# Streaming the expert weights by chunks of 128 inner columns, in slots of 640 rows

## What was changed

The weights are no longer split ahead and stored. Each 128-column piece of W1 and 128-row piece of W2 is loaded once in the expert stage's order, split, and put into one of 14 entries of a ring in SBUF. The work goes by slots: four early tiles of expert 0 (512 rows), a slot of 128 rows for the rest of expert 0, and one slot of 640 rows for each other expert, with overflow slots under a condition. Inside a slot the work goes by 8 chunks: the up product has the weights stationary and the token rows moving (512, 128, or twice 320 columns), so that the hidden values come out already turned, and the down product of a chunk is accumulated in one bank for each tile of 128 rows. The dense stage is free of weight jobs until its last group. Output is zeroed, and the table's pads too, right after the attention.

```diff
+ET = 4
+ST = 5
+SR = ST * P
...
+ENTRIES = 14
...
-    split_dram = nc.dram_tensor("split_weights", (2, EJOBS, 2, P, JCOLS), F32, kind="Internal").ap()
...
+        def entry(k, c, m, l):
+
+            return We[:, (k * HC + c) % ENTRIES, m, l, :]
...
+        def tiles_below(k):
+
+            return ET if k < 0 else SMALL + 1 if k == 0 else ST * (k + 1)
+
+        def width(k):
+
+            return 512 if k < 0 else P if k == 0 else HALF
+
+        def halves(k):
+
+            return 1 if k <= 0 else 2
...
-                sp.dma_start(split_dram[m, at, 0].rearrange("p (c n) -> p c n", c=DC), high[buf].bitcast(F32)).then_inc(ej_stored[buf], 16)
-                sp.dma_start(split_dram[m, at, 1].rearrange("p (c n) -> p c n", c=DC), job_raw[buf]).then_inc(ej_stored[buf], 16)
...
+            def load_job(n, e):
+
+                after(sp, ej_low, n - RAW + 1)
+                c, m = n // 2 % HC, n % 2
+                if m == 0:
+                    sp.dma_start(raw[n % RAW][:].rearrange("p (k n) -> p k n", k=DC), e[0][c]).then_inc(ej_loaded[n % RAW], 16)
                 else:
-                    sp.wait_ge(ej_low, JOBS + b - 3)
-                src = w1_v[b // 2, b % 2] if b < LOADED // 2 else w2_v[(b - LOADED // 2) // 2, b % 2]
-                sp.dma_start(job_raw[buf], src.rearrange("p (c n) -> p c n", c=DC)).then_inc(ej_loaded[buf], 16)
-            for b in range(LOADED):
-                load_first(b)
-
-            jobs = W1COLS // JCOLS
-            pieces = [(m, l, job) for m in range(2) for job in range(0, jobs, 2) for l in range(2)]
-
-            def load_expert(e):
-
-                for n, (m, l, job) in enumerate(pieces):
-                    col = m * W1COLS + job * JCOLS
-                    dst = W[:, e % 2, l, col:col + 2 * JCOLS].bitcast(F32).rearrange("p (j n) -> p j n", j=2)
-                    if n > 1:
-                        sp.wait_ge(weights_loaded[n % 2], ((e - 1) * len(pieces) // 2 + n // 2) * 16)
-                    sp.dma_start(dst, split_dram[m, e * jobs + job:e * jobs + job + 2, l].rearrange("j p n -> p j n")).then_inc(weights_loaded[n % 2], 16)
-                    if n == len(pieces) // 2 + 1:
-                        sp.sem_inc(w1_ready, 1)
-                for i in range(2):
-                    sp.wait_ge(weights_loaded[i], e * len(pieces) // 2 * 16)
-                sp.sem_inc(w2_ready, 1)
-            sp.wait_ge(ej_low, JOBS + LOADED // 2)
-            sp.sem_inc(w1_ready, 1)
-            sp.wait_ge(ej_low, JOBS + LOADED)
-            sp.sem_inc(w2_ready, 1)
-            sp.wait_ge(accumulated, NG * FC)
-            load_expert(1)
+                    sp.dma_start(raw[n % RAW][:], e[1][c]).then_inc(ej_loaded[n % RAW], 16)
...
-                if n < JOBS:
-                    nc.gpsimd.tensor_tensor(job_raw[buf].bitcast(F32R), job_raw[buf], high[buf].bitcast(F32), ALU.subtract).then_inc(ej_low, 1)
-                else:
-                    high_w, low_w = first_dst(n - JOBS)
-                    nc.gpsimd.tensor_tensor(low_w, job_raw[buf], high_w.bitcast(F32), ALU.subtract).then_inc(ej_low, 1)
-
+                nc.gpsimd.tensor_tensor(entry(k, c, m, 1), raw[n % RAW][:], entry(k, c, m, 0).bitcast(F32), ALU.subtract).then_inc(ej_low, 1)
...
-                for q in range(2):
-                    for c in range(DC):
-                        ins = nc.scalar.activation(hq[c * Q:(c + 1) * Q, :].rearrange("p (k q i) -> p k q i", q=2, i=Q)[:, :, q],
-                                                   src[q * Q:(q + 1) * Q, :, c], ACT.Copy)
-                ins.then_inc(h_moved, 1)
...
+            def high_of_h(k, c, h):
+
+                act.wait_ge(up_done, half_no(k, c, h) + 1)
+                after(act, down_done, seq_no(k, c) - 1)
+                w = width(k)
+                nc.scalar.activation(hs[seq_no(k, c) % 2][:, 0, h * w:(h + 1) * w], h_bank(k, c, h)[:, 0:w], ACT.Relu).then_inc(h_high, 1)
...
-                for q in range(2, DC):
-                    for c in range(DC):
-                        nc.vector.transpose(dst[c * Q:(c + 1) * Q, :, q], src[q * Q:(q + 1) * Q, :, c])
...
+            def low_of_h(k, c, h):
+
+                dve.wait_ge(h_high, half_no(k, c, h) + 1)
+                w = width(k)
+                buf = hs[seq_no(k, c) % 2]
+                nc.vector.scalar_tensor_tensor(out=buf[:, 1, h * w:(h + 1) * w], in0=h_bank(k, c, h)[:, 0:w], scalar=0.0,
+                                               in1=buf[:, 0, h * w:(h + 1) * w].bitcast(F32), op0=ALU.max, op1=ALU.subtract).then_inc(h_low, 1)
...
-            def up_half(j, par, e, f):
-                for d in range(DC):
-                    for wl, xl in ((0, 0), (1, 0), (0, 1)):
-                        ins = nc.tensor.matmul(h2_ps[par][:, f * 512:(f + 1) * 512], xe[par][:, xl, d * P:(d + 1) * P], weights(e, wl, d * FE + f * 512),
-                                               start=(d == 0 and wl + xl == 0), stop=(d == DC - 1 and xl == 1))
-                if f:
...
+            def expert_up(k, c):
+
+                pe.wait_ge(ej_low, job(max(k, 0), c, 0) + 1)
+                if c == 0:
+                    pe.wait_ge(xe_low, tiles_below(k))
+                w = width(k)
+                for h in range(halves(k)):
+                    if k < 0 and c < 2:
+                        pe.wait_ge(gated, NG * FC - 1 + c)
+                    elif half_no(k, c, h) == 2 * HC + 2:
+                        pe.wait_ge(slotted, NG)
+                    else:
+                        pe.wait_ge(h_low, h_free(k, c, h))
+                    x = xe[0] if k < 0 else xe_small if k == 0 else xe[k % 2]
+                    for d in range(DC):
+                        for wl, xl in ((0, 0), (1, 0), (0, 1)):
+                            ins = nc.tensor.matmul(h_bank(k, c, h)[:, 0:w], entry(max(k, 0), c, 0, wl)[:, d * P:(d + 1) * P],
+                                                   x[:, xl, d, h * w:(h + 1) * w],
+                                                   start=(d == 0 and wl + xl == 0), stop=(d == DC - 1 and xl == 1))
                     ins.then_inc(up_done, 1)
...
+            def expert_down(k, c, tiles, last):
+
+                pe.wait_ge(ej_low, job(max(k, 0), c, 1) + 1)
+                pe.wait_ge(h_low, half_no(k, c, halves(k) - 1) + 1)
+                for t in tiles:
+                    if c == 0:
+                        y_free(k, t)
+                    for hl, wl in ((0, 0), (1, 0), (0, 1)):
+                        ins = nc.tensor.matmul(ye_ps[SMALL if k == 0 else t][:], hs[seq_no(k, c) % 2][:, hl, t * P:(t + 1) * P],
+                                               entry(max(k, 0), c, 1, wl),
+                                               start=(c == 0 and hl + wl == 0), stop=(c == HC - 1 and wl == 1))
+                    if c == HC - 1 and t < last_tile(k):
+                        ins.then_inc(y_ready, 1)
+                if last:
                     ins.then_inc(down_done, 1)
...
+            down(last * FC + FC - 2, FC - 2, last)
+            expert_up(-1, 0)
+            down(last * FC + FC - 1, FC - 1, last)
+            expert_up(-1, 1)
+            turn_x2(last, 0)
...
+            for k in range(0, E):
+                for c in range(HC):
+                    expert_up(k, c)
+                    if c:
+                        expert_down(k, c - 1, tiles_of_slot(k), True)
                     else:
-                        with pe.If(tiles1 > j):
-                            expert_down(j - 1, 1 - par)
-            with pe.If(tiles1 > SLOTS):
-                expert_down(SLOTS - 1, (SLOTS - 1) % 2)
+                        expert_down(k - 1, HC - 1, tiles_of_slot(k - 1), True)
+            expert_down(E - 1, HC - 1, tiles_of_slot(E - 1), True)
...
```

More of the change, by code:

```diff
@@ L144, in build @@
         x2T = [sbb(f"x2T{i}", [P, DM]) for i in range(2)]
[L146 to L157, removed]
         phase_b.close()
         x_space.close()
+        w_space.close()
         used = [0, 0]
@@ L185, in build @@
[L185 to L192, removed]
+        We = sbc("We", [P, ENTRIES, 2, 2, WB // 2], F32R)
+        part = [sbc(f"part{i}", [P, DM]) for i in range(ST)]
@@ L220, in build @@
[L220 to L227, removed]
+        xe_small = sbc("xe_small", [P, 2, DC, P], F32R)
+        xm_early = sbc("xm_early", [P, ET, META])
+        xm = [sbc(f"xm{i}", [P, ST, META]) for i in range(2)]
@@ L228, in tmp @@
+        masked_id = sbc("masked_id", [P, SL, ST], I32)
+        rows = sbc("rows", [P, SL, ST], I32)
+        B_AT = TAIL + DC * N * 4
+        skip_to(B_AT + xs_at)
+        hs = [sbc(f"hs{i}", [P, 2, SR], F32R) for i in range(2)]
+        skip_to(B_AT + gate_at)
+        xe = [xe0, sbc("xe1", [P, 2, DC, SR], F32R)]
+        arena_used = [0]
         def tmp(*shape, dt=F32):
@@ new lines, in jobs, with load_x @@
+            def jobs(first, count):
+                for n in range(first, min(first + count, E * HC * 2)):
+                    load_job(n, (w1_v[n // (2 * HC)], w2_v[n // (2 * HC)]))
```

(137 more changed lines are left out.)

938 lines of the change are left out of this document (402 added, 536 removed).

## What the kernel has to compute

```python
noisy_logits = logits + noise_scale * noise
top2 = np.argpartition(-noisy_logits, 2, axis=1)[:, :2]
...
for e in range(E):              # E = 8
    for k in range(2):
        mask = top2[:, k] == e
        h = np.maximum(x[mask] @ w1[e], 0.0)              # 512 -> 1024
        out[mask] += top2_w[mask, k, None] * (h @ w2[e])  # 1024 -> 512
```

## The kernel as it stood

| | |
|---|---|
| time, median of 3 runs | 1086.32 us (1080.15 to 1087.25) |
| span of the profiled execution | 1081.9 us |
| PE busy | 991.5 us (92%) |
| PEld / DVE / ACT / POOL busy | 851.7 / 638.2 / 525.8 / 380.6 us |
| dense up L1395, 384 columns, x1152 | 219.2 us busy, 3.0 us idle before them |
| dense down L1410, 512 columns, x864 | 217.7 us busy, 6.2 us idle before them |
| expert up L1489, 512 columns, x960 | 226.9 us busy, 8.8 us idle before them |
| expert down L1497, 512 columns, x960 | 228.6 us busy, 7.3 us idle before them |
| first expert matmul starts / last ends | 604.17 / 1068.3 us |
| last wait of the last tile's output | gather issued at 1066.80, sum on DVE at 1070.74 us |
| DMA, mean over the span | 208 GB/s; read 140.42 MB, written 85.82 MB |

### Its profile

One profiled execution on the slowest core, in us unless ns is written; L12 is line 12 of the kernel. 1 busy time (PEld: TensorE's weight loads), 2 busy tenths in 40 slices (PEclk: granted clock), 3 DMA queues, 4 the chain that ended last, 5 costly groups with the idle time before them and its releaser, 6 DMA issues.

```text
span 1081.9 us, 19654 instructions
## 1 busy us (share of the span) xinstructions
PE 991.5 (92%) x5376; PEld 851.7 (79%) x5377; DVE 638.2 (59%) x1433; ACT 525.8 (49%) x1216; POOL 380.6 (35%) x384
## 2 busy tenths in 40 slices
PE   5767778999999999999999996999999999999994
PEld 4656668999889889899898875878888888788883
DVE  3677773343544554536535686767767676676762
ACT  4677774444645645456435533344444434344441
POOL 3455553434454544544534331221212121121211
PEclk8899888999999999999999998999999999999997
DMA  6677663989889988988643682487868586858221
GB/s 151 151 183 189 155 155 100 284 262 290 273 285 307 308 282 263 323 273 257 234 127 106 188 283 59 144 263 242 251 183 253 172 267 172 259 170 278 70 60 46
DMA packets 251085, 224.96 MB, mean 208 GB/s; under 512 B 102284, under 2 KB 179084, under 8 KB 251024
## 3 DMA queue, kind: packets, MB, share of 16 engines
q1 hardware_dynamic: 212944, 184.76, 57.0%
q0 software_dynamic: 9280, 28.62, 7.6%
q10 hardware_dynamic: 28800, 10.83, 4.4%
HBM read 140.42 MB, written 85.82 MB: 209 GB/s over the span
## 4 chain that ended last, share of the span: by engine, by line
PE 58%; DMA 10%; DVE 9%; issue 8%; ACT 7%; ACTq 3%; POOL 2%; SPq 1%; DVEq 1%; POOLq 0%; another core or an unknown queue 0%
PE bank L1395 15%; PE bank L1410 14%; PE bank L1497 12%; PE bank L1489 11%; DMA w_raw<-moe_w_in 3%; DMA part<-out,yrow 2%; ACT hq L845 2%; DVE gs L1025 2%; ACTq L828 2%; DMA out<-y_sb,yrow 2%; PE bank L1434 1%; POOL W L589 1%; ACT he L854 1%; PE bank L1332 1%; DMA split_weights<-raw 1%
## 5 line engine op out<-in xcount | busy, mean ns | idle before, releaser
L1497 PE MATMUL bank<-W,he 128*128 (+1 forms) x960 | 228.6, 393 | 7.3 <-DVE he L1143 7.1
L1489 PE MATMUL bank<-W,xe 128*128 (+1 forms) x960 | 226.9, 392 | 8.8 <-DVE xe L1113 8.8
L1410 PE MATMUL bank<-W,gs 128*128 128x512 f32 x864 | 217.7, 397 | 6.2 <-DVE gs L1025 6.2
L1395 PE MATMUL bank<-xs,W 128*128 128x384 f32 x1152 | 219.2, 340 | 3.0 <-DVE xs L1020 3.0
L1497 PEld LDWEIGHTS bank<-W,he 128*128 128x128 f32 x960 | 179.3, 188 | 50.9 <-issue 11.6
L1489 PEld LDWEIGHTS bank<-W,xe 128*128 128x128 f32 x960 | 181.4, 189 | 47.7 <-issue 9.2
L1395 PEld LDWEIGHTS bank<-xs,W 128*128 128x128 f32 x1152 | 202.1, 190 | 8.9 <-issue 3.6
L1410 PEld LDWEIGHTS bank<-W,gs 128*128 128x128 f32 x864 | 161.5, 188 | 38.8 <-DVE gs L1025 8.0
L845 ACT ACTIVATE hq<-bank 32x256 f32<-32x256 f32 x320 | 119.7, 374 | 105.4 <-issue 96.1
L1025 DVE TENSOR_TENSOR gs<-gate,gs 128x384 fp32r<-128x384 f32 x96 | 96.6, 1006 | 125.1 <-ACT gs L784 110.1
L599 POOL TENSOR_TENSOR raw<-raw,xT 128x512 fp32r<-128x512 f32 x84 | 109.4, 1310 | 157.0 <-ACT xT L809 156.9
(11 more groups left out here) (172 smaller groups left out, 1019.0 us busy)
## 6 DMA issues: line engine op xcount, KB each, us to landing
W<-split_weights SPq DMA_DIRECT2D x112, 512.0 KB
raw<-moe_w SPq DMA_DIRECT2D x128, 256.0 KB
split_weights<-raw SPq DMA_DIRECT2D x112, 256.0 KB
split_weights<-xT SPq DMA_DIRECT2D x84, 256.0 KB
xg<-x_by_expert ACTq DMA_DIRECT2D x160, 64.0 KB
split_weights<-high SPq DMA_DIRECT2D x28, 256.0 KB
q_raw<-q SPq DMA_DIRECT2D x32, 144.0 KB, 3.1
k_raw<-k SPq DMA_DIRECT2D x32, 144.0 KB, 3.8
```

The costliest lines, as they stand in the source:

```text
L1395: ins = nc.tensor.matmul(h_ps[c % 2][:, 0:TG], w_in_s[:, wl, c, d], xs[:, xl, d], start=(d == 0 and wl + xl == 0), stop=(d == DC - 1 and x ...
L1410: ins = nc.tensor.matmul(y_ps[t][:], gs[c % 2][:, gl, t * P:(t + 1) * P], w_out_s[:, wl, c], start=(c == 0 and gl + wl == 0), stop=(c == F ...
L1489: ins = nc.tensor.matmul(h2_ps[par][:, f * 512:(f + 1) * 512], xe[par][:, xl, d * P:(d + 1) * P], weights(e, wl, d * FE + f * 512), start= ...
L1497: ins = nc.tensor.matmul(ye_ps[par][:], he[par][:, hl, c * P:(c + 1) * P], weights(e, wl, W1COLS + c * DM), start=(c == 0 and wl + hl == 0 ...
```

## Forecast, written ahead of the run

PE was taken to bound the kernel where the change acts, so the change was read as matmuls and PE's waits: 1086.3 + 11.3 - 13.6 + 13 - 6 - 3 = 1088; predicted 1087 us, range 1066 to 1108.

## Timing with the edit

The kernel now needs 11.4% more time.

The changed kernel takes 1206.45 us (median of 4 runs, 1200.7 to 1209.83) against 1083.24 us before (4 runs): a ratio of 1.114, 95% interval 1.1074 to 1.1207. It is 123 us slower.

A forecast was written before the change was run, and what follows sets the result against it.

The forecast's parts named there:

- The matmuls: Expert stage on PE: 457.7 us of products added for 446.4 us removed, 11.3 us more.
- The dense stage: Dense stage: weight jobs leave ACT, DVE and POOL; of 9.2 us waited by PE, 6 us come off.
- The waits of the new expert stage: New expert stage: waits of its own on PE, 3, 4 and 6 us, together 13 us added.
- 13, about what goes away: Expert stage: 13 us of new waits, set against 13.6 us the old stage loses beyond its matmuls, transposes and logits.
- the fourth early tile: Before the first up product: four early tiles must be ready, a wait of 3 us.
- the 128-row slot's scatter: 128-row slot: it waits for the last scatter, 4 us.
- DVE in that slot: 128-row slot: DVE has five tiles to turn and split in 17 us of matmuls, 6 us of waits.
- The end: End of the kernel: it waits no more for a late gather, 3 us less.
- A forecast of no change: Whole kernel: 1087 us predicted; chance 0.45 within 1%, 0.27 faster and 0.28 slower by over 1%.
- the old stage's loss: Old expert stage: 13.6 us lost beyond matmuls, transposes and logits, 8.79 in one wait with a slow restart; taken off.

## Review

### Why the prediction was wrong

The prediction was 1087 us, with a range of 1066 to 1108, from a sum of 1088; the kernel took 1206.45 us, where the one before took 1083.24.

**The matmuls: right in kind, a little too dear.** The prediction took the same 5120 rows, and 150 ns for a product with 320 columns moving, between the 173 to 181 ns of 384 columns and the 101 ns of 16 columns, 110 ns for 128 columns and 232.5 for 512: 457.7 us of matmuls for 446.4 before. Measured were 147, 107 (1.29 us for 12) and 227 to 228 ns. At those rates the early slot takes 43.5 us (192 products), the 128-row slot 10.3 + 5.5 and seven slots 388.6: 447.9 us, hardly more than before. The smaller products are not what made the kernel slow.

**The dense stage: right in direction.** The prediction took 6 us off, since the splitting of the expert weights leaves this stage. The stage takes 424.8 us instead of 434.2, 9.4 less. That was read from the two timelines and not tried by itself.

**The waits of the new expert stage: the step that failed.** The prediction had "13, about what goes away": 3 us for the fourth early tile, 4 for the 128-row slot's scatter and 6 for DVE in that slot. These three places are real, though in sum larger. The wait for the fourth early tile was 6.1 us with a slow restart behind it; moving the routing two chunks ahead gave 6.3 us back. PE waited 3.8 us at the start of the 128-row slot, near the 4, but not for the scatter: the tile was there and turned at 642.13 us, and ACT made its high part only at 650.99, behind weight pieces; with the tile ahead of two of them in ACT's program, and one order on DVE changed with it, the wait fell from 3.28 to 1.39 us. That term came out by luck. In the 128-row slot another order of the preparation gave 7.3. But nothing was put down for slots 1 to 7, because ACT, DVE and POOL each have little work there. That is where the time went. In slots 1 to 6 the five tiles of the next slot are prepared by a ring: the tile's load, the turn on DVE, ACT's high part and behind it two weight pieces, POOL's low parts, SP's weight loads into the buffers freed by that, and the next tile's load behind them in SP's program. Once around takes 9.55 us where PE has 6.94 us of matmuls, and the hidden values that PE needs stand behind the turn in DVE's queue. A slot took 73 us instead of 55.5. Of the 580.8 us from the dense stage to the last matmul, 447.9 are the matmuls, 4 the transposes and logits, and 129 are waits and slow restarts; 13 were predicted.

This ring is the main cause of the 123 us, and it is shown: with nothing changed but that DVE and ACT prepare each tile one chunk later, the kernel took 1113.3 us instead of 1206.5, and slots 1 to 7 took 395.8 us instead of 496.5, a gain of 100.7 us with the same work on every engine. Issuing the tile loads one chunk earlier instead gave 62 us. Halving POOL's subtraction, whose pair took 2.56 us and then 1.44, brought the period from 9.55 to 8.54 us and gave 31 us, though POOL is busy for only 41% of the time in slots 1 to 6.

**The clock.** No term was set aside for it. Where PE waits in each chunk the granted clock is 0.92 (slots 1 to 6); with the wait gone it is 0.99, and PE's busy time for the same matmuls falls from 369.85 to 337.93 us: about a third of the gain of 100 us is the clock. Behind a wait of 4.3 us, 12 products took 3.53 us that take 1.92 at the full clock, so a wait costs some 1.6 us more than its length.

**The end: wrong in sign.** The prediction took off 3 us, since the last tile's output no longer waits for a late gather. That gather is gone, but the last scatter is issued 4.1 us after the last matmul as it was before (4.0), behind the scatters of the slot's four other tiles, and the time from the last matmul to the end grew from 13.6 to 31.0 us. The seven overflow slots, none of them used, are seven skipped blocks in every engine's program. Without them the kernel took 1193.8 us, and from the last scatter's issue to the end 12.2 us instead of 26.9. With one condition around all seven, on top of the late preparation, that time was 13.3 us instead of 26.6, with the same code still in the program. The 14.7 us over seven blocks are 2.1 us a block. In the Trainium skill, "Advanced Engine Details and Errata", section "Control Flow Timing", a compare-and-branch takes about 108 ns. That does not account for the cost here: what the trace shows beside the branches are 24 instruction fetches in the last 55 us, against one without the blocks. With the one condition 9 of the 24 are left. That the fetches are the cost was not tried apart from the jumps.

**What was forecast, and for what.** A forecast of no change fits the layout, and not this order of its queues. With the ring opened, one condition around the overflow, and the two orders ahead of slot 1 put right, the kernel took 1085.3 us, a ratio to the one before of 1.004 (0.9994 to 1.0084), within 2 us of the 1087 us forecast. That closeness is partly luck: in that kernel the matmuls are 10 us cheaper than the prediction had them, while the waits from the dense stage on are some 17.6 us for 13, and the time behind the last matmul is 17.3 us for 10.6. PE was the bound before, and the time of its matmuls in the expert stage is the same (446.4 and 447.9 us), so the layout alone has little to gain.

Three slips in the prediction's figures change nothing: the old stage's loss is 13.7 us and not 13.6, the matmuls of the 128-row slot are 16 us and not 17, and the sum of 1088 was given as 1087.

What stays open is the rest ahead of slot 1: in the best version the 128-row slot takes about 24 us for 16 us of matmuls. The preparation of slot 1 stands behind it, in which SP's issues for a tile and its two weight pieces take 3.2 us where PE has 2.05 us of matmuls a chunk; no order tried took that away, and that it is the bound was not tried by itself.

### What to carry to other kernels

Beside the busy time of each engine, follow one buffer around: if load, turn, split and free come back to the queue that issues the next load, the sum of the links and not the busiest engine can set the pace, and one step of slack between issue and use (100.7 us here, for five changed lines) was worth more than a link made 1.1 us shorter (31 us). In an in-order queue put what PE waits for ahead of what is prepared for later. Put one condition around code for rare cases, not one for each of its cases: seven skipped blocks cost 14.7 us.

### What the runs showed of the hardware

Seven unused blocks at the end of every engine's program cost 14.7 us, 2.1 us a block, and one jump over all seven 0.4 to 1.1 us (12.6 to 13.3 us from the last scatter to the end in the kernels that have it, 12.2 in the one without the blocks).

DVE's subtraction for the gated values became twice as fast without any change to it. These are DVE's groups from 300 to 500 us, before and after (columns as in part 5 of the page):

```profile
L1025 DVE TENSOR_TENSOR gs<-gate,gs 128x384 fp32r<-128x384 f32 x43 | 49.0, 1140 | 64.4 <-ACT gs L784 51.7 <-issue 12.8
L1189 DVE TENSOR_TENSOR gate<-bank,gate 128x384 f32<-128x384 f32 x44 | 24.3, 552 | 39.4 <-ACT gate L873 39.4
```

```profile
L1024 DVE TENSOR_TENSOR gs<-gate,gs 128x384 fp32r<-128x384 f32 x45 | 25.0, 557 | 47.8 <-ACT gs L806 47.7
L1193 DVE TENSOR_TENSOR gate<-bank,gate 128x384 f32<-128x384 f32 x44 | 24.5, 557 | 83.1 <-ACT gate L880 83.1
```

With POOL splitting weights beside it the operation took 1140 ns, with POOL nearly idle 557; the one that reads a PSUM bank and one SBUF tile took 552 and 557. In the Trainium skill, "SBUF — State Buffer", section "Who interferes with whom", a DVE instruction with two SBUF inputs contends with GpSimd instructions that read SBUF, and one with at most one SBUF input, outside the 2-port modes, does not; the trace agrees in both. It cost PE little in the dense stage: 6.2 us waited for this operation before, none after.

In the expert stage there is a longer hold. In several executions a small DVE operation that started 0.5 to 0.7 us ahead of a run of POOL's subtractions ended with the last of them. These are from the kernel in which slot 1's loads stand together, and the last two from the kernel after:

```profile
702.09 3.22 DVE L1107 TENSOR_TENSOR rows<-masked_id,far 128x5 int32<-128x5 int32 x1
...
702.74 2.53 POOL L643 TENSOR_TENSOR We<-raw,We 128x512 fp32r<-128x512 f32 x2
...
817.67 3.17 DVE L1120 COPY slot_w<-xm 128x5 f32<-128x5 f32 x1 [11.62 <-DMA xm<-x_by_expert]
818.31 2.49 POOL L643 TENSOR_TENSOR We<-raw,We 128x512 fp32r<-128x512 f32 x2
```

```profile
634.60 5.62 DVE L1224 TENSOR_SCALAR valid<-valid 128x35 f32<-128x35 f32 x1
...
635.14 5.04 POOL L639 TENSOR_TENSOR We<-raw,We 128x512 fp32r<-128x512 f32 x4
```

The first two kinds take 0.15 to 0.17 us elsewhere, and the neighbours of the third, of the same size, 0.2. The first two held PE for 1.5 and 4.4 us, and the third stands ahead of hidden values for which PE waits 1.7 us. It was not tried what happens when POOL's subtractions are moved away from them.
